# The token mix made by ScalarE and GpSimd instead of GpSimd and VectorE

### Which function is being tuned?

```python
x_prev = np.concatenate([np.zeros((B, 1, D)), x[:, :-1, :]], axis=1)
xk = mu_k * x + (1.0 - mu_k) * x_prev
xr = mu_r * x + (1.0 - mu_r) * x_prev
k = np.maximum(xk @ w_k, 0.0)
v = k * k @ w_v
r = 1.0 / (1.0 + np.exp(-(xr @ w_r)))
return r * v
```

### Which lines change?

ScalarE makes both products. The one with the current tokens goes to the space of the low part (xm_raw lies over it), the one with the previous tokens to the x_mix buffer, both one slot ahead of the mix. GpSimd adds them in the slot of the mix. The wait for the previous step's matrix products moves from the high part's copy to the first product. VectorE's mix is gone; the copy to the high part and the subtraction for the low part stay.

```diff
-        xm, _ = hi_lo("xm", 0, "xm", [P, 2 * CT, HALF])
+        xm, xm_raw = hi_lo("xm", 0, "xm", [P, 2 * CT, HALF])
...
 # GpSimd
-            def mix_prev(step, m):
+            def mix(step, m):
                 kind, c = MIXES[m]
-                if step == 0 and m == 0:
-                    pool.wait_ge(mu_ready, 1)
-                name = "nB" if step % 2 else "nA"
-                wait_apart(pool, passed["pool"], (t_free[T_BANK[name]], T_NTH[step // 2 * CT + c, name]),
-                           (xm_lo, reach(step, 2 * CT, m + 1 - MIX_SLOTS) if m >= MIX_SLOTS
-                             else reach(step - 1, 2 * CT, 2 * CT)))
-                nc.gpsimd.tensor_scalar(x_mix[:, m % MIX_SLOTS, :], x_all[:, x_cols(step, c, 0)],
-                                        one_mu[:, kind, c:c + 1], 0.0, ALU.mult, ALU.add).then_inc(prev_ready, 1)
+                pool.wait_ge(prev_ready, step * (2 * CT) + m + 1)
+                now = xm_raw[:, kind * CT + c, :]
+                nc.gpsimd.tensor_tensor(x_mix[:, m % MIX_SLOTS, :], now, x_mix[:, m % MIX_SLOTS, :],
+                                        ALU.add).then_inc(mix_ready, 1)
...
                 for step, m in mixes_at(slot - MIX_LO_LAG):
                     mix_lo(step, m)
-                for step, m in mixes_at(slot + MIX_PREV_LEAD):
-                    mix_prev(step, m)
+                for step, m in mixes_at(slot):
+                    mix(step, m)
...
 # ScalarE
+            def mix_prev(step, m):
+                kind, c = MIXES[m]
+                if step == 0 and m == 0:
+                    act.wait_ge(mu_ready, 1)
+                name = "nB" if step % 2 else "nA"
+                act.wait_ge(t_free[T_BANK[name]], T_NTH[step // 2 * CT + c, name])
+                act.wait_ge(xm_lo, reach(step, 2 * CT, m + 1 - MIX_SLOTS) if m >= MIX_SLOTS
+                            else reach(step - 1, 2 * CT, 2 * CT))
+                act.wait_ge(m_filled, reach(step - 1, GROUPS, ACT_READS))
+                nc.scalar.activation(xm_raw[:, kind * CT + c, :], x_all[:, x_cols(step, c, 1)], ACT.Copy,
+                                     scale=mu[:, kind, c:c + 1])
+                nc.scalar.activation(x_mix[:, m % MIX_SLOTS, :], x_all[:, x_cols(step, c, 0)], ACT.Copy,
+                                     scale=one_mu[:, kind, c:c + 1]).then_inc(prev_ready, 1)
...
             def mix_hi(step, m):
                 kind, c = MIXES[m]
                 act.wait_ge(mix_ready, reach(step, 2 * CT, m + 1))
-                act.wait_ge(m_filled, reach(step - 1, GROUPS, ACT_READS))
                 nc.scalar.activation(xm[0][:, kind * CT + c, :], x_mix[:, m % MIX_SLOTS, :], ACT.Copy).then_inc(xm_hi, 1)
...
                 for step, m in mixes_at(slot - MIX_HI_LAG):
                     mix_hi(step, m)
+                for step, m in mixes_at(slot + MIX_PREV_LEAD):
+                    mix_prev(step, m)
...
 # VectorE
-            def mix(step, m):
-                kind, c = MIXES[m]
-                dve.wait_ge(prev_ready, step * (2 * CT) + m + 1)
-                nc.vector.scalar_tensor_tensor(x_mix[:, m % MIX_SLOTS, :], x_all[:, x_cols(step, c, 1)],
-                                               mu[:, kind, c:c + 1], x_mix[:, m % MIX_SLOTS, :], ALU.mult,
-                                               ALU.add).then_inc(mix_ready, 1)
...
-                    if piece == "mix":
-                        mixes(slot)
...
-                    mixes(GATE_AT + step * TURN_SLOTS + u)
```

More of the change, by code:

```diff
@@ L1249, in gated @@
                                             ALU.mult).then_inc(m_read_dve, 1)
-            def mixes(slot):
-                for step, m in mixes_at(slot):
-                    mix(step, m)
             def gated_slot(slot):
```

### Where does the old version spend its time?

The page is one execution under the profiler, slowest core; times in us unless marked ns, Lnnn a source line. Parts: engine busy times, 40 slices in busy tenths (PEclk is TensorE's granted clock), DMA queues, the critical chain, the costliest instruction groups (busy, mean ns, idle before and its releaser), DMA issues.

```text
span 920.5 us, 16464 instructions
## 1 busy us (share of the span) xinstructions
PE 875.0 (95%) x5797; PEld 769.7 (84%) x5797; DVE 515.2 (56%) x1193; ACT 377.8 (41%) x950; POOL 396.7 (43%) x684
## 2 busy tenths in 40 slices
PE   5876889999999999999999999999999999999998
PEld 4665678888899988998899997888888888888898
DVE  3667577878878788788766754124322422242232
ACT  2575576557565675656634442121111112111111
POOL 4575888766967769677755615400000000000000
PEclk9997799999999999999999999999999999999999
DMA  4661212141131320413013114100110020010010
GB/s 103 196 182 39 64 42 52 28 104 40 45 100 27 86 58 20 98 46 87 1 46 154 46 53 163 51 1 1 46 52 1 23 75 1 1 47 1 1 46 24
DMA packets 79968, 51.74 MB, mean 56 GB/s; under 512 B 60240, under 2 KB 69072, under 8 KB 79888
## 3 DMA queue, kind: packets, MB, share of 16 engines
q1 hardware_dynamic: 79888, 50.70, 19.0%
HBM read 41.17 MB, written 9.51 MB: 55 GB/s over the span
## 4 chain that ended last, share of the span: by engine, by line
PE 76%; issue 7%; POOL 7%; DVE 5%; ACT 4%; DMA 1%; SPq 1%; DVEq 0%; POOLq 0%; ACTq 0%
PE psum L174 57%; PE psum L782 6%; PE psum L738 4%; PE psum L753 3%; POOL sq L661 2%; ACT z L970 2%; POOL v_hl L584 1%; PE psum L719 1%; DVE p_t L1174 1%; DVE z L1156 1%; POOL z L598 1%; PE psum L763 1%; POOL k_lo L665 1%; PE psum L849 1%; PE psum L836 1%
## 5 line engine op out<-in xcount | busy, mean ns | idle before, releaser
L1314 DVE SCALAR_TENSOR_TENSOR hid_lo<-psum,hid_hi 128x512 fp32r<-128x512 f32 (+1 forms) x60 | 38.3, 638 | 154.5 <-ACT hid_hi L1081 154.5
L1081 ACT ACTIVATE hid_hi<-psum 128x512 fp32r<-128x512 f32 (+1 forms) x60 | 33.3, 555 | 201.5 <-PE psum L174 201.5
L598 POOL TENSOR_SCALAR z<-cum_k,cum_qp 128x128 f32<-128x128 f32 (+4 forms) x160 | 92.5, 587 | 47.5 <-DMA cum_k<-cum_scratch 34.7
L970 ACT ACTIVATE z<-z,z_min 128x128 f32<-128x128 f32 (+4 forms) x160 | 95.0, 596 | 36.2 <-DVE z_min L1156 36.0
L174 PE MATMUL psum<-u_hi,c_hi 128*128 128x512 f32 (+1 forms) x240 | 90.3, 376 | 0.0
L174 PE MATMUL psum<-hid_hi,c_hi 128*128 128x512 f32 (+1 forms) x240 | 90.0, 375 | 0.0
L174 PE MATMUL psum<-hid_hi,c_lo 128*128 128x512 f32 (+1 forms) x240 | 88.6, 369 | 0.0
L174 PE MATMUL psum<-u_hi,c_lo 128*128 128x512 f32 (+1 forms) x240 | 88.6, 369 | 0.0
L174 PE MATMUL psum<-hid_lo,c_hi 128*128 128x512 f32 (+1 forms) x240 | 88.6, 369 | 0.0
L174 PE MATMUL psum<-u_lo,c_hi 128*128 128x512 f32 (+1 forms) x240 | 88.6, 369 | 0.0
L1156 DVE CUSTOM_DVE_ANT_0 z<-psum,z 128x128 f32<-128x128 f32 (+4 forms) x160 | 70.5, 478 | 24.8 <-PE psum L738 18.1
(11 more groups left out here) (131 smaller groups left out, 2171.9 us busy)
## 6 DMA issues: line engine op xcount, KB each, us to landing
cum_k<-cum_scratch SPq DMA_DIRECT2D x32, 288.0 KB, 3.6
q_raw<-in_q SPq DMA_DIRECT2D x32, 144.0 KB, 2.6
k_raw<-in_k SPq DMA_DIRECT2D x32, 144.0 KB, 3.0
mixed_scratch<-gate SPq DMA_DIRECT2D x32, 144.0 KB, 1.8
x_t<-mixed_scratch SPq DMA_DIRECT2D x8, 576.0 KB, 4.6
out<-o_sb SPq DMA_DIRECT2D x18, 256.0 KB, 2.0
v_raw<-in_v SPq DMA_DIRECT2D x32, 128.0 KB, 2.3
c_raw<-in_moe_w_ch SPq DMA_DIRECT2D x4, 768.0 KB, 6.5
```

Source lines behind the costliest of these rows:

```text
L598: done = nc.gpsimd.tensor_scalar(z_view(h, i), cum_k[0:r, h, 0:n], -1.0, cum_qp[0:r, i, h:h + 1], ALU.mult, ALU.add)
L970: nc.scalar.activation(w, w, ACT.Exp, bias=z_min[0:SIZE[i], h, i:i + 1], scale=-1.0, accum_out=z_sum[0:SIZE[i], p % 2, i, h:h + 1]).then_i ...
L1081: nc.scalar.activation(hid[f % 3][0][:, 0, 0:WIDTH[j]], s_bank[f % 2][:, 0:WIDTH[j]], ACT.Relu)\
L1314: nc.vector.scalar_tensor_tensor(lo, s_bank[f % 2][:, 0:WIDTH[j]], 0.0, hi.bitcast(F32), ALU.max, ALU.subtract).then_inc(hid_lo, 1)
```

### How long did it take before?

| What | us |
|---|---|
| median of three runs | 922.5 |
| profiled execution, span | 920.5 |
| TensorE busy | 875.0 (95%) |
| VectorE busy | 515.2 (56%) |
| GpSimd busy | 396.7 (43%) |
| ScalarE busy | 377.8 (41%) |
| busy in the 100 us from 300 to 400: TensorE, VectorE, GpSimd, ScalarE | 98.79, 80.52, 72.98, 63.75 |

### What was predicted before the run?

TensorE, about 99% busy between 200 and 500 us, was taken as the bound; waits around 4 us in five turns, about 20 us, with the first mixes at perhaps nothing net, led to 940 us, range 923 to 957.

### Did it help?

Run time stayed within half a per cent, up by 0.40%.

The kernel with the change takes 928.26 us (median of 15 runs, 926.72 to 931.64); the kernel before, timed beside it, takes 926.17 us (15 runs, 920.48 to 928.24). The ratio is 1.0040, with a 95% interval of 1.0024 to 1.0055: slower by 0.4%, some 4 us by the mean of all runs; the medians differ by 2.1 us.

A forecast was written before the change was run, and what follows sets the result against it.

The forecast's parts named there:

- the case that came, within half a per cent: Whole kernel: the changed kernel's time stays within half a per cent of the kernel before; chance 0.13.
- TensorE leaves no room between 200 and 500 us, so what counts is a new wait: Between 200 and 500 us: TensorE about 99% busy, at most a few microseconds of gaps to win; another engine's delay matters.
- ScalarE comes to wait for GpSimd's subtractions ahead of the exponentials, and the weights' copy ends some 5 us late: Turns starting a new pair: ScalarE's early mixes m3 and m4 need freed x_mix buffers; weights' copy ends near 370.8, not 365.5.
- TensorE waits about 4 us in each of five turns, about 20 us: Five turns starting a new pair: transpose banks come free 4 to 5 us late; TensorE waits around 4 us each.
- The first, latency-bound mixes cost perhaps nothing net, and VectorE's relief is off the path: First mixes: perhaps no net cost; removing 64 VectorE operations of 654 ns does not shorten the path.
- The additions take 0.7 to 0.8 us on GpSimd and the products 444 ns on ScalarE: All mixes: GpSimd additions replace 64 scalings of 504 ns; 128 ScalarE copies, about 444 ns each, add some 57 us there.

### Why was the prediction wrong: a loss rightly seen, a gain put at nothing?

The change makes the kernel 0.4% slower because it does two large things that nearly cancel. In the profiled executions the woven part of attention and channel block, from the first gate of the channel block to the last, grows from 384.8 to 401.3 us, since ScalarE now waits for GpSimd to free the ring of mix buffers ahead of its exponentials, and TensorE in turn waits for a transpose bank. The startup, up to that first gate, shrinks from 135.7 to 125.6 us, since VectorE's mixes of step 0, the first of the eight steps, had been held up to 4.95 us beside packed GpSimd subtractions and are no longer there.

Forecast were 940 us, slower by about 17, with 923 to 957 as the range. Measured were 928.3 against 926.2. The time lies in the range and the direction is right, but the size is not; the case that came, within half a per cent, had been given 0.13. That the range holds the time is no merit of the sum: the loss was forecast nearly as it came, and a gain of nearly the same size stood against it.

- **TensorE leaves no room between 200 and 500 us, so what counts is a new wait.** This held. TensorE's busy time in the stretch from 300 to 400 us was 98.8 us before and 94.2 after.
- **ScalarE comes to wait for GpSimd's subtractions ahead of the exponentials, and the weights' copy ends some 5 us late.** This held in kind and nearly in size. The waits were 2.19 and 2.23 us in the turn looked at, and the first copy of the transposed attention weights came 4.0 us later in its turn. With the wait removed, and every operation kept, the kernel took 912.2 us instead of 928.3, and its woven part 384.0: the coupling through three buffers is the loss, not ScalarE's 51 us of added busy time.
- **TensorE waits about 4 us in each of five turns, about 20 us.** Measured were 17.3 us over these five turns, but put together otherwise. The long wait was 2.1 to 2.5 us in each turn, less than forecast; the waits for transpose banks sum to 13.1 us against 1.5 before. The forecast did not have the granted clock: in four of the turns it was 0.50 for some 3 us, in three of them just behind the wait. The turn that kept 1.00 lost 2.4 us, the others 2.9 to 4.3. So the near agreement of the totals is in part luck. With the new way in steps 1 to 7 alone, and the startup as before, the woven part took 401.4 us and the kernel 943.9 against 926.9, so the loss is whole without step 0.
- **The first, latency-bound mixes cost perhaps nothing net, and VectorE's relief is off the path.** This is the step that failed: a term put at nothing was worth about 16 us the other way. With the new way in step 0 alone the kernel took 911.1 us against 926.9, 1.7% faster than before; with two mixes of step 0 alone 914.6, 1.2% faster. The number was in view: in the profile before, the mix on VectorE has a median of 654 ns and a maximum of 4949, and the maximum was passed over. In the startup VectorE is on the path; TensorE was busy for only 73% of the first 100 us there.
- **The additions take 0.7 to 0.8 us on GpSimd and the products 444 ns on ScalarE.** The additions took 804 ns. The products took about 525 and start every 0.43 us when packed. Unlike the copy that gave the 444, they have a scale per partition. The Trainium skill, "ScalarE: Activation LUTs", section "What ACT_TABLE_LOAD costs", says that each pointer operand of this kind adds about 93 ns to an activation; the trace agrees, with 528 ns against 437 for the copy of the same shape without one.

That much of the gain was a matter of what stood beside VectorE's mix, and not of the work taken off VectorE, is shown by the kernel before with two of GpSimd's weight subtractions moved three slots later: 916.2 us against 922.7, with the two mixes at 1.35 us instead of 5.38. That is 6.5 us of the 12 that the two mixes were worth; two later mixes were still held there, for 2.63 and 2.06 us. The Trainium skill, "SBUF — State Buffer", section "Who interferes with whom", says that a VectorE instruction with two SBUF inputs contends with a GpSimd instruction that reads SBUF, and that the order of issue decides which of two such instructions blocks. The traces agree that the two contend: VectorE's mix reads x_all and x_mix, both in SBUF, while its subtraction for p_t reads one input from PSUM and took 1.17 us for two beside the first of the same weight subtractions in the kernel with the change. Here the measurement goes further: one mix was held until 0.36 us after a row of several packed GpSimd instructions.

Not settled: the startup won 10.1 us in the profiles, and nearly 16 in the timed runs with step 0 alone, where the held mix had cost TensorE 4.97. In the profile before, the granted clock was 0.63 from 70 to 82 us and 0.60 from 88 to 99, against 1.00 and 0.98 after the change, so the clock that fell at the wait is a likely part of the rest, along with other mixes held for up to 2 us. No run separated them. Nor are the mixes held alike each time: with the new way in steps 1 to 7 alone the startup, the same work as before, took 142.1 us instead of 135.7.

### What carries over to other kernels?

When work moves to another engine, read the wait that moves with it: a buffer's release that an engine used to find in its own list becomes a wait on another engine's whole queue, and it holds all that stands behind it. Keep such products out of a short ring; here a place that was free anyway was worth 16 us. Read the maxima as well as the medians: one instruction at 4.95 us among 64 of 0.65 was the sign of 12 us, won by taking it and the next one off VectorE, and moving its neighbours on GpSimd was enough to win about half of them.

### What did the runs show of the hardware that was not expected?

A VectorE instruction with two SBUF inputs was held not for one GpSimd instruction but through a packed row of them: 4.95 us beside the rest of four v_hl subtractions and two weight subtractions, and 6.68 us beside four packed subtractions (wk_lo, xm_lo, wk_lo, wv_lo) in the kernel with the new way in steps 1 to 7. It ended 0.35 to 0.36 us after the last of the row in both. Yet beside the same four v_hl subtractions alone, two such instructions came through in 1.35 us, and GpSimd's four took 2.40 us instead of 1.97. What lets VectorE in between two GpSimd instructions was not tried.

A wait of TensorE of 2.53 us amid full work was followed by 3 us at a granted clock of 0.50, and the transposes behind it took 1.62 us instead of 0.88. In the startup of the kernel before, the wait of 4.97 us was followed by more of it: the granted clock was 0.50 from 75.4 to 82 us. From 70 to 82 us it was 0.63, and 0.86 in the kernel with the two subtractions moved. A wait did not bring it every time: of five waits of 2.1 to 2.5 us in as many turns, two were followed by none.
